# RWKV attention and two MoE layers in one kernel: up to the sixth of seven doubling levels, VectorE rescales r of both heads in one operation, and POOL rescales k alone

### What does this kernel compute?

```python
# r, k, v, w: (B=4, H=8, S=768, D=48); u: (H, D)
for t in range(S):
    cur = einsum('bhd,bhe->bhde', u * k[t], v[t])
    y[t] = einsum('bhd,bhde->bhe', r[t], state + cur)
    state = w[t][..., None] * state + einsum('bhd,bhe->bhde', k[t], v[t])
x = y as (B*S, 384)
xn = x / sqrt(mean(x*x) + 1e-6) * rms_g
g = xn @ w_gate                                  # 384 -> 1536
x = ((g * sigmoid(g)) * (xn @ w_val)) @ w_out    # 1536 -> 384
h = maximum(maximum(x @ w1, x @ w2), x @ w3)     # 384 -> 768
out = h @ w_out2                                 # 768 -> 384
```

### What does the change do?

In levels 0 to 5 VectorE now multiplies both planes of rB, on all 128 partitions, by the decays in one operation of 128 x 512 elements (the zeros stay zeros); POOL no longer touches r there. At the last level each engine still does one head. The waits follow.

```diff
@@ TensorE: scores @@
-                after(pe, r_even_scaled, a, STEPS, r_nth(a, duo, level - 1, j))
-                after(pe, r_odd_scaled, a, STEPS, r_nth(a, duo, level - 1, j))
+                after(pe, r_scaled, a, STEPS, r_nth(a, duo, level - 1, j))
                 after(pe, k_scaled, a, STEPS, k_nth(a, duo, level - 1, j))
@@ VectorE @@
-            def rescale_r_even(a, duo, level, j):
+            def rescale_r(a, duo, level, j):
...
-                new, old = r_rights(j, level, 0)
-                tt(new, old, block_decay(2 * duo + j, 1 << level, 0, HEAD_ROWS[0]), ALU.mult).then_inc(r_even_scaled, 1)
+                if level == LEVELS - 1:
+                    new, old = r_rights(j, level, 0)
+                    tt(new, old, block_decay(2 * duo + j, 1 << level, 0, HEAD_ROWS[0]), ALU.mult).then_inc(r_scaled, 1)
+                else:
+                    n, h = PAIRS * T // (2 << level), 1 << level
+                    rights = rB[j][:, :, :, :].rearrange("p o q (n two h) -> p o (q n) two h", two=2, h=h)[:, :, :, 1, :]
+                    decay = half(wT[2 * duo + j][:, :, :], h, 0)[:, :, 0:1].unsqueeze(1).broadcast_to([P, 2, n, h])
+                    tt(rights, rights, decay, ALU.mult).then_inc(r_scaled, 1)
 
             def double_blocks(a, duo, level, j):
...
-                after(dve, r_even_scaled, a, STEPS, r_nth(a, duo, level, j))
-                after(dve, r_odd_scaled, a, STEPS, r_nth(a, duo, level, j))
+                after(dve, r_scaled, a, STEPS, r_nth(a, duo, level, j))
+                if level == LEVELS - 1:
+                    after(dve, r_odd_scaled, a - 1, B, 2 * duo + j + 1)
                 after(dve, k_scaled, a, STEPS, k_nth(a, duo, level, j))
@@ POOL: rescale @@
-                if not (first_tile(a) and level == LEVELS - 1):
+                if level == LEVELS - 1 and not first_tile(a):
                     new, old = r_rights(j, level, 1)
                     tt(new, old, block_decay(b, h, 0, HEAD_ROWS[1]), ALU.mult).then_inc(r_odd_scaled, 1)
```

More of the change, by code:

```diff
@@ L170, in rwkv_moe_kernel @@
         u_taken = sem("u_taken")
-        r_even_scaled = sem("r_even_scaled")
+        r_scaled = sem("r_scaled")
         r_odd_scaled = sem("r_odd_scaled")
@@ L514, in attended @@
                 if not first_tile(a):
-                    after(pe, r_even_scaled, a, STEPS, r_nth(a, duo, LEVELS - 1, j))
-                    after(pe, r_odd_scaled, a, STEPS, r_nth(a, duo, LEVELS - 1, j))
+                    after(pe, r_scaled, a, STEPS, r_nth(a, duo, LEVELS - 1, j))
+                    after(pe, r_odd_scaled, a - 1, B, b + 1)
                     after(pe, r_left_copied, a - 1, 2 * B, 2 * b + 2)
@@ L905, in rescale_r_even @@
                     after(dve, tot_done, a, STEPS, tot_nth(a, duo, level - 1, j))
-                    after(dve, r_even_scaled, a, STEPS, r_nth(a, duo, level - 1, j))
+                    after(dve, r_scaled, a, STEPS, r_nth(a, duo, level - 1, j))
                 else:
@@ L1044, in duo_steps @@
                 for level in range(LEVELS):
-                    rescale_r_even(a, duo, level, 0)
+                    rescale_r(a, duo, level, 0)
                     take_scores(a, duo, level, 0)
                     slot(2 * level)
-                    rescale_r_even(a, duo, level, 1)
+                    rescale_r(a, duo, level, 1)
                     take_scores(a, duo, level, 1)
@@ L1159, in rescale @@
                     after(pool, tot_done, a, STEPS, tot_nth(a, duo, level - 1, j))
-                    after(pool, r_odd_scaled, a, STEPS, r_nth(a, duo, level - 1, j))
                     after(pool, k_scaled, a, STEPS, k_nth(a, duo, level - 1, j))
@@ L1163, in rescale @@
                     after(pool, kw_in[b], a, 32, 32)
-                    after(pool, r_in[j], a, 32 * DUOS, 32 * (duo + 1))
                 if level:
@@ L1172, in rescale @@
                     after(pool, k_used, a, B, 2 * duo + 1)
-                if not (first_tile(a) and level == LEVELS - 1):
+                if level == LEVELS - 1 and not first_tile(a):
                     new, old = r_rights(j, level, 1)
                     tt(new, old, block_decay(b, h, 0, HEAD_ROWS[1]), ALU.mult).then_inc(r_odd_scaled, 1)
-                    after(pool, r_odd_scaled, a, STEPS, r_nth(a, duo, level, j))
+                    after(pool, r_odd_scaled, a - 1, B, b + 1)
             def inverse_rms(a, duo, j):
```

### What does the profiler show before the change?

How to read it: one execution, slowest core, us unless ns; L and a number is a source line. 1 busy time by engine, 2 the same in 40 slices (tenths; PEclk the granted TensorE clock), 3 DMA queues, 4 the chain that set the end, 5 groups by cost and what they waited for, 6 DMA issues and landing times.

```text
span 1040.6 us, 16737 instructions
## 1 busy us (share of the span) xinstructions
PE 997.7 (96%) x5680; PEld 882.3 (85%) x5680; DVE 623.3 (60%) x1047; ACT 246.2 (24%) x488; POOL 489.2 (47%) x540
## 2 busy tenths in 40 slices
PE   4778988899999999999999999999999999999998
PEld 4778988888888888888888888888888888888988
DVE  7878798988776877778776867444332212121221
ACT  2132312222123121222122212333322212121211
POOL 7656586857574757566674757212010201011111
PEclk9689999999999999999999999999999999999999
DMA  6533312212112120303021220201301010101000
GB/s 200 161 89 96 97 46 77 74 50 96 58 60 63 55 97 3 108 12 133 18 88 34 91 63 5 92 31 61 122 0 61 1 61 8 53 15 45 23 8 31
DMA packets 36221, 64.65 MB, mean 62 GB/s; under 512 B 4928, under 2 KB 22720, under 8 KB 36160
## 3 DMA queue, kind: packets, MB, share of 16 engines
q1 hardware_dynamic: 30288, 52.12, 15.2%
q10 hardware_dynamic: 5872, 11.80, 3.5%
HBM read 54.46 MB, written 9.44 MB: 61 GB/s over the span
## 4 chain that ended last, share of the span: by engine, by line
PE 84%; DVE 5%; POOL 5%; issue 3%; ACT 1%; DMA 0%; SPq 0%; ACTq 0%; POOLq 0%; DVEq 0%
PE ps_sc L503 10%; PE ps_acc L484 8%; PE ps_acc L486 8%; PE ps_acc L485 8%; PE ps_gate L484 6%; PE ps_gate L486 6%; PE ps_val L484 6%; PE ps_gate L485 6%; PE ps_val L486 5%; PE ps_val L485 5%; PE ps_desk L527 3%; PE ps_sc L486 2%; PE ps_sc L484 2%; PE ps_sc L485 2%; POOL kT L1168 2%
## 5 line engine op out<-in xcount | busy, mean ns | idle before, releaser
L503 PEld LDWEIGHTS ps_sc<-rB,kT 128*128 128x128 f32 x1152 | 155.8, 202 | 36.8 <-DVE rB L913 18.0
L503 PE MATMUL ps_sc<-rB,kT 128*128 128x128 f32 x1152 | 162.2, 288 | 25.8 <-DVE A L938 10.6
L1168 POOL TENSOR_TENSOR kT<-kT,wT 128x256 f32<-128x256 f32 x164 | 140.0, 853 | 83.9 <-PE ps_sc L503 56.4
L1236 POOL TENSOR_TENSOR h_lo<-h2f,h_hi 128x512 fp32r<-128x512 f32 x36 | 46.3, 1285 | 247.5 <-ACT h_hi L857 247.5
L1139 POOL TENSOR_TENSOR h_lo<-act_h,h_hi 128x512 fp32r<-128x512 f32 (+1 forms) x83 | 97.7, 1178 | 108.8 <-ACT h_hi L707 104.2
L1175 POOL TENSOR_TENSOR rB<-rB,wT 64x256 f32<-64x256 f32 x144 | 121.1, 841 | 11.3
L913 DVE TENSOR_TENSOR rB<-rB,wT 64x256 f32<-64x256 f32 x144 | 96.1, 672 | 30.4 <-PE ps_sc L503 23.7
L484 PE MATMUL ps_gate<-x_hi,wg_hi 128*128 128x512 f32 (+1 forms) x252 | 97.0, 385 | 8.9 <-DVE act_h L888 6.9
L707 ACT ACTIVATE h_hi<-act_h 128x512 fp32r<-128x512 f32 (+1 forms) x84 | 47.9, 571 | 230.4 <-DVE act_h L891 230.2
L938 DVE COPY_PREDICATED A<-mask,ps_sc 128x512 f32<-128x512 uint8 x120 | 98.9, 824 | 0.0
L484 PE MATMUL ps_acc<-h_hi,wo_hi 128*128 128x512 f32 (+1 forms) x252 | 95.7, 380 | 0.5 <-POOL h_lo L1139 0.3
(11 more groups left out here) (136 smaller groups left out, 2028.7 us busy)
## 6 DMA issues: line engine op xcount, KB each, us to landing
kT<-in_k_channels SPq DMA_DIRECT2D x24, 256.0 KB, 3.4
wT<-in_w_channels SPq DMA_DIRECT2D x24, 256.0 KB, 4.0
rB<-in_r_channels SPq DMA_DIRECT2D x48, 128.0 KB, 2.6
kL<-in_k_tokens SPq DMA_DIRECT2D x24, 192.0 KB, 2.4
rL<-in_r_tokens SPq DMA_DIRECT2D x24, 192.0 KB, 2.5
vL<-in_v_tokens SPq DMA_DIRECT2D x24, 192.0 KB, 2.4
x_scratch<-x1s SPq DMA_DIRECT2D x6, 768.0 KB, 4.4
xn<-x_scratch SPq DMA_DIRECT2D x6, 768.0 KB, 4.3
```

The source lines that it names most:

```text
L503: last = mm(ps_sc[:, j, q * T:(q + 1) * T], kT[2 * duo + j][:, q, :], rights, start=True, stop=True)
L1168: tt(half(kT[b][:, :, :], h, 0), half(kT[b][:, :, :], h, 0), block_decay(b, h, 1), ALU.mult).then_inc(k_scaled, 1)
```

### How fast was the old version?

| what | value |
| --- | --- |
| time, median of 3 (lowest, highest) | 1040.18 us (1038.83, 1042.09) |
| the profiled execution's own time | 1042.37 us |
| its span in the profile | 1040.6 us |
| busy: PE, DVE, POOL, ACT | 997.7, 623.3, 489.2, 246.2 us |
| chain that ended last: PE, DVE, POOL, issue | 84%, 5%, 5%, 3% |
| POOL's rescaling of k (128x256, x164) | 140.0 us, mean 853 ns |
| POOL's rescaling of odd r to rB (64x256, x144) | 121.1 us, mean 841 ns |
| VectorE's rescaling of even r to rB (64x256, x144) | 96.1 us, mean 672 ns |
| VectorE's taking of scores (128x512, x120) | 98.9 us, mean 824 ns |
| single two-operand operations of VectorE in the timeline: 64x256, 128x384, 128x512 (act_h, one operand in PSUM) | 0.41, 0.56, 0.67 us |
| PE's waits from 0 to 260 us: for A, for rB of VectorE, for rB of POOL | 10.6, 8.9, 2.5 us |

### What was predicted before the run?

TensorE was taken to bound steady tiles, and waits alternating between POOL's k and r to set tile 1's chain; 1040.2 - 3 (tile 1) + 1 (tile 0) = 1038.2 us, range 1032 to 1046 us.

### What happened to the run time?

Run time stayed within half a per cent, down by 0.42%.

| | before | after |
| --- | --- | --- |
| time, median of 20 executions each | 1040.60 us | 1036.24 us |
| lowest, highest | 1038.45, 1043.48 us | 1031.87, 1040.35 us |
| ratio after/before, 95% interval | | 0.9958 [0.9945, 0.9971] |
| profiled execution: its own time, its span | 1042.37, 1040.6 us | 1035.13, 1033.2 us |
| busy: PE, DVE, POOL | 997.7, 623.3, 489.2 us | 994.7, 631.9, 389.0 us |

The kernel became 4.4 us faster (0.42%); the forecast was 2.0 us less (from 1040.2 to 1038.2). The two profiled executions lie 7.4 us apart in their spans, more than the medians do, and the executions after spread over 8.5 us where those of before spread over 5.0 us.

A forecast was written before the change was run, and what follows sets the result against it.

The forecast's parts named there:

- Steady tiles: nothing: Steady tiles: TensorE is busy 100 of 100 us, so VectorE's or POOL's gains and losses cannot show; 0 us.
- Tile 0: 1 us slower: Tile 0, where VectorE also splits weights: expected 1 us more.
- VectorE's added 0.27 us per step: VectorE's r operation, estimated to lengthen from 0.41 us to about 0.68 us; 48 such operations lie in tiles 0 and 1.
- Tile 1: 3 us faster: Tile 1: the chain loses about 0.7 us of POOL per step, VectorE takes over; some 3 us less expected.
- POOL's alternation of k and r: Tile 1: the chain of waits alternates between POOL's k and POOL's r, 0.68 to 0.85 us each.
- The rival that I gave: Tiles 0 and 1: VectorE limits, holds do not shrink, half of 13 us hits TensorE: 1046.7 us; slower by over 0.3%: 0.25.
- 32 to 39: Whole kernel: added VectorE busy time in us, estimated from 120 to 144 operations lengthening from 0.41 to about 0.68 us.

### Why was the prediction right in direction and too small?

The main cause of the measured outcome: POOL no longer has to scale r of the odd head behind every k while TensorE is not yet saturated, in tiles 0 and 1. With the change in tile 0 alone the kernel took 1037.2 us against 1042.1 us, which is about as much as the whole change brought at first (1036.2 against 1040.6 us). Tile 1's own gain is 4.4 us in the trace, but by the traces and the mean clocks a fallen TensorE clock takes it back in many executions.

**Steady tiles: nothing.** This held. I argued that TensorE is busy for 100 of 100 us there, so that neither POOL's relief nor VectorE's longer operation can show. In all eight traces the span behind tile 1 is 825.1 to 826.1 us, 825.5 us before and 825.2 us after, and TensorE stays at 100 of 100 us.

**Tile 0: 1 us slower. This step failed.** I counted VectorE's added 0.27 us per step and its splitting of weights, and took VectorE for the limit. With the change in tile 0 alone the median fell by 4.9 us, and tile 1 started at 125.3 instead of 130.3 us. POOL was part of the limit there: in tile 0's first duo its r took 1064 ns in the mean, up to 1.57 us, TensorE waited 2.2 us for it, and VectorE stood idle 3.6 us ahead of its doublings of the decays, which by the kernel's waits come behind POOL's r; after the change it does not stand idle there. A longer operation on the engine that I thought full replaced a wait for the other one. Of the 5.0 us in the trace, 3.3 are the first duo's, and the mean clock there does not explain them (0.66 before and in three traces with the change, which are 2.7 to 4.2 us earlier). The other 1.7 us are the second duo's: before, TensorE waited 1.91 us for VectorE at 80 us and ran at 0.50 of its clock right behind, and with the change this wait is gone. That it is the change and not chance is likely: with the change in tile 0 alone 5 of 6 executions have a mean clock of 0.990 or more, before 2 of 29. No run in tile 0 separates the waits for POOL's r from POOL's time in its queue and from what POOL takes from VectorE, so how the gain divides among them stays open.

**Tile 1: 3 us faster.** The mechanism was right for the work itself, and its size a little small: tile 1 takes 80.4 us instead of 84.8 us, 4.4 us less, where the clock does not fall. That POOL's alternation of k and r set the pace is shown by giving POOL a filler operation of the old length in the new kernel, for which no other engine waits: the levels of tile 1's first duo go from 21.3 us back to 24.9 us (24.6 us before). With a filler of memsets, equally long, they take 23.0 us, and the whole of tile 1 takes 83.7 us: between half and three quarters of the gain is POOL's own time, and the rest goes with POOL's reading, beside which VectorE's operations take longer (890 ns for its r, against 754 ns beside the memsets and 823 ns with no filler).

**What I did not foresee: the clock.** With the change in tile 1 alone the kernel did not get faster (ratio 1.0007 [0.9995, 1.0018]). TensorE now reaches the end of each duo early and then waits 2.1 us at one place for VectorE's last taking of scores, where before it waited 1.7 us and 1.05 us at two. Behind five of eleven such holes of 2.0 to 2.1 us in tile 1, over five traces, the granted clock fell to 0.50, which is 1.2 GHz for 2.4; one drop in the whole change cost 3.2 us of tile 1. With tile 1 alone changed 11 of 12 executions had a mean clock under 0.984, with both tiles changed 10 of 26; why the share differs is not shown. With TensorE given idle matmuls in the hole the clock stayed at 1.00 in tile 1's trace, and none of 6 executions had such a mean, against 1 of 6 without them beside it.

The Trainium skill (TensorE: Matmul & The Clock Gate, What's actually happening) says that a gate lets through all or half of the clock's pulses by how busy TensorE has lately been, and that the moment of the change is not tied to the kernel's start. The traces agree: the same 2.1 us hole of the same kernel is followed by a clock of 1.00 in one execution and of 0.50 in another.

**The sum.** I had 1040.2 - 3 + 1 = 1038.2 us; it is 3 to 5 us less for tile 0 (2.7 and 3.2 us in the two traces of the whole change, 5.0 us in that of tile 0 alone) and, for tile 1, anything between 0 and 4.4 us less, by the clock. That the total lies only 2 us under the forecast is in part luck: tile 0 was missed by 4 to 6 us, and what the clock takes from tile 1 hides some of it. The 20 executions at first gave 4.4 us less in all (0.9958 [0.9945, 0.9971]), 6 later ones on another occasion 7.5 us less (0.9929 [0.9915, 0.9944]); the intervals just fail to meet, and the share of executions with a mean clock under 0.984, 9 of 20 and 1 of 6, is a difference between them. The rival that I gave, VectorE as the true limit and 13 us of longer operations half of which fall on TensorE, did not come: VectorE's busy time rose by 8.6 us and not by 32 to 39: its r operations took 26.4 us more, and its doublings of the decays, which no longer come behind POOL's r, 21.7 us less.

What stays open: why tile 1's holes bring a drop in some executions and not in others, how tile 0's gain divides, and whether filling the hole pays; with it the kernel took 1034.2 us against 1033.7 us without, in executions that were mostly undisturbed anyway.

### What carries over to other kernels?

When work moves from one engine to another, count not only what the receiver executes but also what the giver's queue had been holding back, its own next operation and whatever waits for it. Here GpSimd operations that read SBUF cost twice, in their own queue and in what VectorE's operations took longer beside them; a filler that reads and one that only writes help to tell the two apart. Look at where TensorE's idle time ends up, not only at how much is left: a gain that gathers small waits into one hole can be paid back in clock.

### What did the runs show of the hardware?

- Behind holes of 2.0 to 2.1 us in TensorE's work in tile 1 the granted clock fell to 0.50 in five of eleven cases; in the two traces without the change in tile 1, where the longest waits of tile 1 are 1.7 us, it did not fall there. A hole need not be that long: in tile 0, among other waits of 1.0 to 1.8 us without a fall, the clock fell behind one of 1.91 us in both traces that have it, and behind one of 1.23 or 1.24 us in two of six.
- A POOL memset of 384 one-byte elements per partition took 418 ns, as long as one of 384 float32 elements in the kernel before (418 ns): here the bytes made no difference.
- VectorE's 128x512 operation with both operands in SBUF took 672 ns at best, 693 ns in the median and up to 1780 ns when held up; POOL's k took 853 ns in the mean before and 995 ns after, beside it.
